# Attention with a routed expert layer on one core: first head loaded and scored in pieces, both transposes of the expert loop side by side, last tile outside the loop

### Which function is being tuned?

```python
# q, k, v: (4, 8, 1152, 64); q is averaged over pairs of rows
q_pool = q.reshape(B, H, S // 2, 2, D).mean(axis=3)              # 576 queries a head
scores = D ** -0.5 * np.matmul(q_pool, k.transpose(0, 1, 3, 2))
attn = softmax(scores)
x = np.matmul(attn, v)                                           # -> (4, 576, 512)
logits = x @ w_gate                                              # 8 experts
local_gate = sigmoid(x @ w_local)
# along each sequence: e = argmax(logits) if s == 0 or local_gate < 0.5, else the e before
h = np.maximum(x[b, s] @ w1[e], 0.0)                             # 512 -> 1024
out[b, s] = softmax(logits)[e] * (h @ w2[e])                     # 1024 -> 512
```

### What does the change do?

Start: q of side 0 is loaded as columns 0 to 255 and 256 to 575 of both row parities, k of side 0 as its first third and the other two thirds, in the order q part, k third, k rest, q rest. DVE makes `qstack` for the first 256 columns alone; the other 320 are made by POOL ahead of its work on side 1. ACT rounds k in three thirds and DVE takes their rests one by one; the first score (`first_score`) does both parts of a third as soon as that third is there, and its third tile waits for `first_q_rest`. ACT rounds k of side 1 between the second and third exponential of phase 0. `WARM_UP` is 18.

Loop: PE's order is `layer1(t)`, `layer2(t - 1)`, `transpose_x(t + 1)`, `transpose_h(t)`. The transposed x goes into two banks (4 and 7), and ACT and DVE save 256 columns each. `hT_full` is stepped once a half, and `layer2` waits for DVE's half only at its fifth column block. The last tile leaves the loop: two of the eight pairs of its `layer1`, `layer2` of the tile before, the other six pairs, `transpose_h`, `layer2`. PE no longer transposes an x for a tile behind the last.

```diff
-WARM_UP = 34
+WARM_UP = 18
+FIRST_Q = 2 * P
...
-        load_q(0, 0)
-        load_k(0, 0)
+        first_q_in = q_t[0, 0].rearrange("p (f t) -> p f t", f=POOL)
+        sp.dma_start(qraw[:, 0, :, 0:FIRST_Q], first_q_in[:, :, 0:FIRST_Q]).then_inc(first_q_part, 16)
+        sp.dma_start(kraw[:, 0, 0:THIRD], k_t[0, 0, :, 0:THIRD]).then_inc(first_k_part, 16)
+        sp.dma_start(kraw[:, 0, THIRD:SEQ], k_t[0, 0, :, THIRD:SEQ]).then_inc(k_loaded[0], 16)
+        sp.dma_start(qraw[:, 0, :, FIRST_Q:NQ], first_q_in[:, :, FIRST_Q:NQ]).then_inc(q_loaded[0], 16)
         load_q(0, 1)
         load_k(0, 1)
...
+        split_q(0, 0, slice(FIRST_Q, NQ)).then_inc(first_q_rest, 1)
         split_q(0, 1).then_inc(first_q[1], 1)
...
+        def first_score():
+            dst = slot(0, 0)
+            pe.wait_ge(first_q[0], 1)
+            for third in range(3):
+                pe.wait_ge(first_k[0], third + 1)
+                for part in range(2):
+                    last = nc.tensor.matmul(dst[:, third, 0:THIRD], qstack[0][:, part, tile_cols(0, 0)],
+                                            kstack[0][:, 0, third * THIRD:(third + 1) * THIRD],
                                             start=(part == 0), stop=(part == 1))
             last.then_inc(ring_full, 1)
...
-        for side in range(2):
-            act.wait_ge(k_loaded[side], 16)
-            nc.scalar.activation(kstack[0][:, side], kraw[:, side], ACT.Copy).then_inc(first_k_round[side], 1)
+        for third in range(3):
+            cols = slice(third * THIRD, (third + 1) * THIRD)
+            act.wait_ge(k_loaded[0] if third else first_k_part, 16)
+            nc.scalar.activation(kstack[0][:, 0, cols], kraw[:, 0, cols], ACT.Copy).then_inc(first_k_round[0], 1)
...
+            if f == 0:
+                act.wait_ge(k_loaded[1], 16)
+                nc.scalar.activation(kstack[0][:, 1], kraw[:, 1], ACT.Copy).then_inc(first_k_round[1], 1)
...
+        for third in range(3):
+            dve.wait_ge(first_k_round[0], third + 1)
+            rest_k(nc.vector, 0, 0, slice(third * THIRD, (third + 1) * THIRD)).then_inc(first_k[0], 1)
...
+        def save_x(t):
+            act.wait_ge(xT_full, t + 1)
+            nc.scalar.activation(xgT[:, 0:DC // 2, :].rearrange("p c d -> p (c d)"), xT_ps[0][:, 0:2 * P], ACT.Copy).then_inc(xT_saved_a, 1)
...
         with pe.Fori(1, SLOTS) as t:
-            with pe.If(t < count):
+            with pe.If(t < last):
                 now, before = experts_of(t)
                 layer1(t, now)
+                layer2(t - 1, before)
                 transpose_x(t + 1)
-                layer2(t - 1, before)
                 transpose_h(t)
-        _, before = experts_of(count)
-        layer2(tile_count(pe, less=1), before)
+        now, before = experts_of(last)
+        layer1(last, now, 0, 2)
+        layer2(tile_count(pe, less=2), before)
+        layer1(last, now, 2, 2 * DC)
+        transpose_h(last)
+        layer2(last, now)
...
                 save_h(t)
                 save_x(t + 1)
+                save_hT(t)
                 save_y(t - 1)
-                save_hT(t)
                 copy_second2(t)
-        save_y(tile_count(dve, less=1))
+        save_y(tile_count(dve, less=2))
+        copy_second2(last)
+        save_h(last)
+        save_hT(last)
+        save_y(last)
```

More of the change, by code:

```diff
@@ L352, in _ @@
         load_v(0)
-        for side in range(2):
[L354 to L357, removed]
+        sp.wait_ge(first_q[0], 1)
+        sp.wait_ge(first_q_rest, 1)
+        load_q(1, 0)
+        sp.wait_ge(first_k[0], 3)
+        load_k(1, 0)
+        sp.wait_ge(first_q[1], 1)
+        load_q(1, 1)
+        sp.wait_ge(first_k[1], 1)
+        load_k(1, 1)
         load_v(1)
@@ L386, in _ @@
                 early_table()
[L389 to L398, removed]
+    ALL_Q, ALL_K = slice(0, NQ), slice(0, SEQ)
@@ L511, in score @@
                     pe.wait_ge(first_q[side], 1)
-                    pe.wait_ge(first_k[side], 1)
+                    pe.wait_ge(first_k[side], 1 if side else 3)
                 else:
@@ L515, in score @@
                     pe.wait_ge(k_split, 2 * (p - 1) + side + 1)
+            if f == 0 and i * P == FIRST_Q:
+                pe.wait_ge(first_q_rest, 1)
             for part in range(2):
@@ L519, in score @@
                                             kstack[p % 2][:, side, third * THIRD:(third + 1) * THIRD],
+                                            start=(part == 0), stop=(part == 1))
+            last.then_inc(ring_full, 1)
+        def first_score():
[6 more added lines that the diff above has]
+                                            kstack[0][:, 0, third * THIRD:(third + 1) * THIRD],
                                             start=(part == 0), stop=(part == 1))
@@ L616, in _ @@
                 turn(f, 0)
-            if scored(f):
+            if f == 0:
+                first_score()
+            elif scored(f):
                 score(f, 0)
@@ L1198, in _ @@
         act.wait_ge(plan_ready, 1)
-        count = tile_count(act)
+        last = tile_count(act, less=1)
         copy_second1(0, first=True)
-        with act.Fori(0, SLOTS) as t:
-            with act.If(t < count):
+        save_x(0)
+        save_h(0)
+        copy_second1(1)
+        save_x(1)
+        save_hT(0)
+        with act.Fori(1, SLOTS) as t:
+            with act.If(t < last):
                 save_h(t)
                 copy_second1(t + 1)
+                save_x(t + 1)
                 save_hT(t)
+        save_h(last)
+        save_hT(last)
     @block.tensor
@@ L1293, in transpose_x, with layer1 @@
             for c in range(DC):
-                last = nc.tensor.transpose(xT_ps[:, c * P:(c + 1) * P], xg[:, c * P:(c + 1) * P], ident[:])
+                last = nc.tensor.transpose(xT_ps[c // 2][:, c % 2 * P:(c % 2 + 1) * P], xg[:, c * P:(c + 1) * P], ident[:])
             last.then_inc(xT_full, 1)
[L1297 to L1308, removed]
+        def layer1(t, expert, first=0, end=2 * DC):
+            if first == 0:
+                pe.wait_ge(w_ready, expert + 1)
+                pe.wait_ge(second1_ready, t + 1)
+                pe.wait_ge(xT_saved_a, t + 1)
+                pe.wait_ge(xT_saved_b, t + 1)
+            for n in range(first, end):
+                half, c = n // DC, n % DC
+                at = c * FF + half * HALF
+                nc.tensor.matmul(h_ps[0:ROWS, half, :], xgT[:, c, 0:ROWS], wbuf[:, bass.ds(weights_at(expert) + at, HALF)],
+                                 start=(c == 0), stop=(c == DC - 1))
+                done = nc.tensor.matmul(h_ps[ROWS:P, half, :], xgT[:, c, ROWS:P], second1[:, at:at + HALF],
+                                        start=(c == 0), stop=(c == DC - 1))
+                if c == DC - 1:
+                    done.then_inc(h_full, 1)
         def transpose_h(t):
@@ L1354, in _ @@
         pe.wait_ge(plan_ready, 1)
-        count = tile_count(pe)
+        last = tile_count(pe, less=1)
         now, _ = experts_of(0)
+        pe.wait_ge(early_y_saved, 1)
         transpose_x(0)
```

67 lines of the change are left out of this document (42 added, 25 removed).

### What did one profiled run look like?

One profiled execution on the slowest core, in us unless ns is written; L12 is line 12 of the kernel. 1 busy time (PEld: TensorE's weight loads), 2 busy tenths in 40 slices (PEclk: granted clock), 3 DMA queues, 4 the chain that ended last, 5 costly groups with the idle time before them and its releaser, 6 DMA issues. The chain is left out here.

```text
span 856.7 us, 14360 instructions
## 1 busy us (share of the span) xinstructions
PE 836.5 (98%) x5400; PEld 536.4 (63%) x5401; DVE 465.8 (54%) x669; ACT 400.5 (47%) x572; POOL 332.3 (39%) x323
## 2 busy tenths in 40 slices
PE   6999999999999999999999998999999999999995
PEld 6887877878878788788788774533333333333331
DVE  4676776766767757767777563622332422323322
ACT  4655655655655656565565551324233232242230
POOL 6574375365366357347338310021222221221211
PEclk8999999999999999999999998999999999999997
DMA  7332333242242284332561006576616373110100
GB/s 277 111 91 103 113 118 97 98 140 69 97 147 63 98 81 145 110 132 70 215 214 41 13 18 221 215 248 230 220 37 205 113 273 124 37 32 19 37 24 18
DMA packets 54327, 100.92 MB, mean 118 GB/s; under 512 B 27589, under 2 KB 27589, under 8 KB 54280
## 3 DMA queue, kind: packets, MB, share of 16 engines
q1 hardware_dynamic: 50712, 90.03, 32.1%
q0 software_dynamic: 3568, 10.23, 3.6%
HBM read 90.78 MB, written 9.99 MB: 118 GB/s over the span
## 5 line engine op out<-in xcount | busy, mean ns | idle before, releaser
L844 DVE TENSOR_REDUCE negmax<-psum 128x1 f32<-128x1152 f32 x144 | 195.3, 1357 | 103.4 <-PE psum L518 86.8
L658 ACT ACTIVATE probs<-psum,negmax 128x1152 f32<-128x1152 f32 x128 | 156.6, 1224 | 56.1 <-DVE negmax L844 51.9
L518 PE MATMUL psum<-kstack,qstack 128*128 128x384 f32 x768 | 169.3, 356 | 2.6 <-ACT probs L658 2.2
L543 PE MATMUL psum<-ident,probs 128*128 128x128 f32 x1152 | 160.8, 276 | 3.2 <-ACT probs L658 2.8
L543 PEld LDWEIGHTS psum<-ident,probs 128*128 128x128 f32 x1152 | 134.4, 142 | 15.7 <-issue 6.2
L518 PEld LDWEIGHTS psum<-kstack,qstack 128*128 128x128 f32 x768 | 130.3, 191 | 10.4 <-ACT probs L658 9.6
L1323 PE MATMUL psum<-wbuf,shared 128*64 x288 | 130.1, 605 | 3.8 <-DVE second L1515 3.8
L1325 PE MATMUL psum<-second,shared 128*64 128x512 f32 x288 | 130.1, 605 | 0.0
L653 ACT ACTIVATE pT<-psum 128x512 f32<-128x512 f32 x160 | 95.2, 595 | 69.8 <-PE psum L543 68.8
L1304 PE MATMUL psum<-wbuf,xgT 128*64 x288 | 127.4, 595 | 0.3 <-issue 0.3
L1306 PE MATMUL psum<-second,xgT 128*64 128x512 f32 x288 | 127.4, 595 | 0.0
(11 more groups left out here) (243 smaller groups left out, 977.1 us busy)
## 6 DMA issues: line engine op xcount, KB each, us to landing
wbuf<-in_w SPq DMA_DIRECT2D x64, 512.0 KB, 4.4
qraw<-in_q_t SPq DMA_DIRECT2D x32, 576.0 KB, 4.3
kraw<-in_k_t SPq DMA_DIRECT2D x32, 576.0 KB, 6.2
vraw<-in_v_t SPq DMA_DIRECT2D x16, 576.0 KB, 4.1
x_rows<-x_out SPq DMA_DIRECT2D x32, 128.0 KB, 2.0
second<-in_w SPq DMA_DIRECT2D x8, 512.0 KB, 7.3
x_rows<-x_out SPq DMA_DIRECT2D x32, 16.0 KB
e_rows<-early_rows SPq DMA_DIRECT2D x4, 72.0 KB, 3.8
```

The lines of the kernel that those rows point to most:

```text
L518: last = nc.tensor.matmul(dst[:, third, 0:THIRD], qstack[p % 2][:, part, tile_cols(side, i)], kstack[p % 2][:, side, third * THIRD:(third ...
L543: last = nc.tensor.transpose(dst[:, i * P:(i + 1) * P], probs[side][:, i, c * P:(c + 1) * P], ident[:])
L658: nc.scalar.activation(probs[side][:, i, :].rearrange("p (a b) -> p a b", a=3), slot(f, i)[:, :, 0:THIRD], ACT.Exp, bias=negmax[:, p % 2, ...
L844: nc.vector.tensor_reduce(negmax[:, p % 2, col:col + 1], slot(f, i)[:, :, 0:THIRD], AX.XY, ALU.max, negate=True).then_inc(max_ready, 1)
```

### How long did it take before?

| | before |
|---|---|
| median of three runs | 859.22 us (855.77, 859.22, 859.75) |
| profiled execution: its time, its span | 858.52 us, 856.7 us |
| PE busy | 836.5 us (98% of the span) |
| DVE, ACT, POOL busy | 465.8, 400.5, 332.3 us |
| HBM read, written | 90.78 MB, 9.99 MB |
| granted TensorE clock, mean | 0.984 |
| attention (to the last projection matmul) | 0 to 520 us |
| routing and the two early tiles | 520 to 559 us |
| expert tiles | 559 to 852 us |

### What was expected?

PE, busy 98% of the span, was taken as the bound, with time to gain only in its waits and wider-spaced matmuls. Start 2.2, loop 4.5 and end 6.8 summed to 13.5 off 858.52; forecast 845.5, range 842 to 851.

### Faster or slower?

Faster: a run takes 0.98% less time than it did.

| | before | after |
|---|---|---|
| median (lowest to highest) | 858.75 us (855.77 to 859.75) | 849.78 us (848.87 to 850.93) |
| runs | 4 | 4 |
| profiled execution: time, span | 858.52, 856.7 us | 849.63, 847.9 us |

The ratio is 0.9902, 95% interval 0.9874 to 0.9930: 9 us faster, where the sum of the forecast was 13.5. The profiled execution of each kernel lies within 0.25 us of its median.

The account below looks back on a forecast made before the run.

Parts of the forecast that it names:

- rival 1: Expert loop: no gain, as layer 2 pays for its start or the x saves delay 0.35; 850, chance 0.14.
- The loop, 0.30 a step: Expert loop: two of four layer/transpose changes go, less a 0.05 wait; 15 steps give 4.5 us, bounds 0 to 5.3.
- rival 3: Expert loop: slower because DVE becomes the bound and layer 2 waits each time; 863.5, chance 0.03.
- The end, 6.8: From layer 1 of tile 16 to the save of y: 6.8 us less, bounds 5.2 to 7.4.
- the sum of 38.31 us to the save of y: From layer 1 of tile 16: 15.35 + 13.84 + 1.8 + 7.32 = 38.31, against 45.08 in the old kernel.
- Then two pairs, layer 2 and six pairs, 13.84 to the h transposes: Tail after the one step: this stretch takes 13.84 us, with copy_second2 (2.36) lying under the six pairs (5.1).
- Rival 4: Code that runs once: waits at five empty steps and one way out, 1.7 us, so 847; chance 0.07.
- The start, 2.2: Kernel start: first maximum begins at 7.65 instead of 9.87, a gain of 2.2 us, bounds 1.0 to 3.4.
- pieces at the same rate from the same origin: Loads of side 0: four pieces of q and k from origin 3.09 land at 3.70, 4.16, 5.07 and 5.83.
- the chain behind it keeps its lengths: Start, behind the first maximum: the chain's lengths stay, so the transposes begin at 16.75.
- the signs: First maximum near 7.65, turn 16.8, step 15.35, layer 1 1.45 to 1.5 behind x transposes, last-tile waits at most 0.8, clock up.
- Rival 2: Start: the clock does not rise before the first scores; 1 us less gain, 846.5, chance 0.16.

Follow-up runs that it names:

- the runs of each part alone: Old start with the changed expert block: 850.04 us (ratio 0.9896); changed start with the expert block of before: 858.48 us (0.9998).
- the first experiment: The changed kernel with PE's loop ending at the last tile's number, no empty steps and no If: 848.89 us (ratio 0.9891).
- five-pair kernel: As the first experiment, with five instead of two pairs of the last tile's layer 1 ahead of layer 2 of the tile before: 848.32 us (0.9878).
- e8_split_copy: As the five-pair kernel, with half of the last tile's copy of second2 made by ACT: 847.60 us (ratio 0.9860).
- e11: As e9, with 34 warm-up transposes: 846.19 us (ratio 0.9871).
- e12: As e11, with q and k of side 0 loaded whole: 845.98 us (ratio 0.9868).
- e9: As e8_split_copy, with POOL starting the other 320 columns of q only after DVE's rests of all three thirds of k: 846.38 us (0.9868).

### Why was the prediction right or wrong?

The measured 849.78 lies in the range (842 to 851), and the direction is right; the size was 13.5 forecast against 9.0. That it lies in the range is partly luck. The upper end was set by rival 1, a loop without its gain, and the loop had its gain; it is the end that measured below its own lower bound (3.4 against 5.2), and the start, whose bound was 1.0, stands at 1.1 in the profiled execution and at nothing in the runs of each part alone.

- **The loop, 0.30 a step: right.** 0.30 to 0.31 measured (15.65 to 15.34), 4.5 for 4.5 from the loop's entry to tile 16. ACT's save of 256 columns took 0.385 and DVE's 0.425, against 0.43 worked out. Rival 1 (no gain in the loop) is out, and so is rival 3: PE waits for DVE in no step of the loop.
- **The end, 6.8: 3.4 measured.** The term that failed is the sum of 38.31 us to the save of y, which has no wait between the loop and the last tile; it measured 41.79. In the profiled execution the difference is the empty steps and what they did to the clock: PE idle for 1.92, then, idle since 816.1, at 1.2 GHz from 819.3 to 822.7, which is 1.7 us of work lost on top. Together that is 3.6, and 3.5 are missing.
- **Behind it a second wait was left out.** "Then two pairs, layer 2 and six pairs, 13.84 to the h transposes" charges nothing ahead of that layer 2, though the part on the loop had just said that DVE's copy ends 5.5 us after the layer 2 before; two pairs and twelve transposes are 3.2. It does not show in the kernel after, where the idle time and the slow clock cover it. With no empty steps it is the 2.08 us of the first experiment, and this is why removing them alone gives the tail 1.4. The five-pair kernel, moved by exactly that arithmetic, came out at 38.99 for 39.0.
- **Rival 4 (code that runs once) named the empty steps.** It had 1.7 us for five of them and the way out; the gap is 1.92. What it missed is the clock. I had given it 0.07. The fetch of the code behind the loop played no part: that code is the same with no empty steps, and the gap is not there. What the 0.74 us of an empty step are made of, the jump over the body among them, no run here takes apart.
- **The start, 2.2: nothing that the runs resolve, 1.1 in the profiled execution.** The term that failed first is "pieces at the same rate from the same origin". It put the rest of k at 5.07; it landed at 6.4 to 7.1 in all nine traces of loads in pieces. It put the rest of q at 5.83; in the kernel after POOL had it at 8.12. The second is the clock: from the last third to the maximum 0.85 were charged and 1.27 measured, since the four matmuls of the last two thirds took 1.65 at 1.2 GHz; and "the chain behind it keeps its lengths" did not hold either (8.43 to 9.76 in the six traces, 9.08 before). The third is DVE beside POOL, whose extra 320 columns I costed only as a delay of side 1: the last two rests took up to 1.71 instead of 1.03. In the kernel after itself this cost nothing, since POOL began at 8.12 and DVE's rests were done at 8.04. POOL's own chain had the length forecast but began 2.3 late: side 1 was ready at 18.05 instead of 16.3, and PE used it at 18.51.
- **Of the signs**, the step (15.34) and layer 1 behind the x transposes (1.46) came as said. The first maximum (9.31 for 7.65), the first transpose (17.74 for 16.8) and the wait at the last tile (1.92 for under 0.8, with the clock down behind it) did not. I had called a first transpose behind 18 a refutation: the kernel after stays below it, and the five other traces of the same start do not (18.34 to 19.71).
- **Rival 2 (the clock does not rise before the first scores)** happened in some executions, the profiled one of the kernel after among them. In the seven traces with 18 transposes up to e8_split_copy the clock rose at 4.9 to 6.6 in four, at 10.3 (after), at 17.9 and at 24.6; in the six traces with 34, the kernel before's among them, at 4.5 to 7.3. These times are read from the pitch of equal matmuls. Its price holds where the clock stays down: in e8, where it rose at 24.6, the chain from the first maximum to the first transpose is 9.76, 0.68 longer than before's, for the 0.7 worked out. In the kernel after the clock rose late and so was still up for the third and fourth score, which made the chain 0.65 shorter. With 34 transposes and nothing else changed (e5_warm34) the median is the same, within an interval of 3.4 us. The spread within e11 and e12 is smaller than within e9, but the runs are too few to call that shown.

### What carries over to other kernels?

When work moves to another place in a loop, walk every buffer that it reads forward from its last writer, and do it again for the first and last step, where the neighbours are different: a distance that is safe in the body was 2.1 us short in the tail. A hardware loop with a fixed bound and an `If` pays for its empty steps as soon as nothing else waits at its end; a loop whose end is the computed number costs nothing here. And helping an engine with another one is worth checking in the helped engine's own durations, not only in the helper's queue. A gain at the start that one trace shows should be read from several: here six traces of the same start spread over 2 us at the first transpose.

### What did the runs show that I had not expected?

- An empty step of PE's loop costs 0.74 us, and five to ten of them in a row are longer than the about 1.8 us that lie under PE's last matmuls.
- DVE's operations on 384 columns of SBUF went from 0.56 to an average of 1.17 beside POOL's elementwise work on other SBUF buffers (3.52 for three, 1.50 for three without it); the one that starts later pays.
- Splitting two transfers with rows of 4.6 KB into four with rows of 1.0 to 3.1 KB delayed the last of the needed pieces by about 0.6 us instead of bringing it forward (6.4 to 7.1 against 5.8 to 6.3). Two things go with it, neither tested alone: the first issue took 0.70 on SP's queue instead of 0.40, and by 9 us the queue had moved 2.05 MB instead of 2.75.
- The granted clock reads 1.00 ahead of its first recorded change. In the kernel before it is said to be full from 0, while the warm-up transposes stand 0.21 apart, which is half speed; the pitch of equal matmuls is the safer reading there.
- After the attention the clock was down until 529.4 in the trace before and until 529.1 in the one after, though PE had resumed 1.6 us earlier in the latter; at the loop's entry 1.1 us of that lead were left.
